# A delta-rule scan with two MLPs on one core: Gram blocks and inverses turned on chip instead of through DRAM

**Profiler page.** How to read it: one execution, slowest core, us unless ns; L and a number is a source line. 1 busy time by engine, 2 the same in 40 slices (tenths; PEclk the granted TensorE clock), 3 DMA queues, 4 the chain that set the end, 5 groups by cost and what they waited for, 6 DMA issues and landing times.

```text
span 907.7 us, 20998 instructions
## 1 busy us (share of the span) xinstructions
PE 829.9 (91%) x9148; PEld 702.9 (77%) x9148; DVE 440.8 (49%) x664; ACT 265.4 (29%) x465; POOL 262.2 (29%) x370
## 2 busy tenths in 40 slices
PE   1265779999999999999999999999999999999998
PEld 1155558878888788878888888878988888898988
DVE  8935756675666465646355444443223241323231
ACT  3111433233224223332243335441222122122221
POOL 3059608823960693078100004420000000000000
PEclk8556889999999999999999999999999999999999
DMA  7989875176445345523613052101010102020000
GB/s 191 196 167 220 182 159 130 53 167 151 115 121 109 100 116 135 109 70 80 144 46 90 11 157 69 53 27 45 27 43 18 53 1 70 1 70 0 35 1 35
DMA packets 136348, 81.00 MB, mean 89 GB/s; under 512 B 97600, under 2 KB 118080, under 8 KB 136256
## 3 DMA queue, kind: packets, MB, share of 16 engines
q1 hardware_dynamic: 133472, 77.46, 35.5%
q10 hardware_dynamic: 2784, 2.20, 0.8%
HBM read 57.90 MB, written 20.45 MB: 86 GB/s over the span
## 4 chain that ended last, share of the span: by engine, by line
PE 77%; SPq 7%; DVE 6%; POOL 5%; DMA 4%; issue 2%; ACT 1%; ACTq 0%; DVEq 0%
PE psum L73 23%; PE psum L77 23%; PE psum L74 23%; POOL sol_tmp L108 2%; POOL sol_f L114 2%; PE psum L737 2%; SPq L373 2%; SPq L415 1%; PE psum L664 1%; DVE sol_f L114 1%; PE psum L744 1%; PE psum L652 1%; PE psum L723 1%; PE psum L673 1%; PE psum L668 1%
## 5 line engine op out<-in xcount | busy, mean ns | idle before, releaser
L1058 DVE TENSOR_TENSOR sq<-relu 128x512 f32<-128x512 f32 x96 | 75.6, 788 | 126.4 <-ACT relu L1203 125.8
L108 POOL TENSOR_TENSOR sol_tmp<-sol_b,sol_f 128x31 f32<-128x31 f32 (+15 forms) x155 | 97.0, 626 | 111.2 <-DMA sol_b<-dram_b 99.4
L77 PE MATMUL psum<-x_lo,wb 128*128 128x512 f32 x324 | 126.1, 389 | 0.0
L74 PE MATMUL psum<-x_hi,wb 128*128 128x512 f32 x324 | 126.1, 389 | 0.0
L73 PE MATMUL psum<-x_hi,wb 128*128 128x512 f32 x324 | 126.0, 389 | 0.0
L73 PE MATMUL psum<-x_hi,win 128*128 128x512 f32 x288 | 116.8, 405 | 6.8 <-ACT x_hi L1193 5.4
L77 PE MATMUL psum<-x_lo,win 128*128 128x512 f32 x288 | 113.8, 395 | 2.1 <-DVE x_lo L1047 1.3
L73 PE MATMUL psum<-sq_hi,wout 128*128 128x512 f32 x288 | 114.7, 398 | 1.0 <-DVE sq_lo L1063 1.0
L1203 ACT ACTIVATE relu<-psum 128x512 f32<-128x512 f32 x96 | 57.3, 597 | 194.3 <-PE psum L77 194.2
L74 PE MATMUL psum<-x_hi,win 128*128 128x512 f32 x288 | 113.7, 395 | 0.0
L77 PE MATMUL psum<-sq_lo,wout 128*128 128x512 f32 x288 | 112.7, 391 | 0.0
(11 more groups left out here) (106 smaller groups left out, 1217.3 us busy)
## 6 DMA issues: line engine op xcount, KB each, us to landing
kz<-in_kT SPq DMA_DIRECT2D x24, 192.0 KB, 3.7
v_t<-in_vn SPq DMA_DIRECT2D x12, 384.0 KB, 3.6
qa<-in_qT SPq DMA_DIRECT2D x24, 192.0 KB, 3.7
nz<-in_kn SPq DMA_DIRECT2D x24, 192.0 KB, 4.8
x2T<-x SPq DMA_DIRECT2D x6, 768.0 KB, 4.1
x_raw<-x2T SPq DMA_DIRECT2D x6, 768.0 KB, 4.7
out_dram<-o_t SPq DMA_DIRECT2D x24, 192.0 KB, 1.9
raw_wb<-in_w SPq DMA_DIRECT2D x18, 192.0 KB, 4.3
```

The costliest lines, as they stand in the source:

```text
L74: nc.tensor.matmul(out, lhs_lo, rhs_hi, start=False, stop=False)
L77: return nc.tensor.matmul(out, lhs_hi, rhs_lo, start=False, stop=last)
L108: taken.append(linked(ops.tensor_tensor(tmp, b[:, 0:r, r:r + 1].broadcast_to(shape), f[:, r:r + 1, c0:c1].broadcast_to(shape), ALU.mult)))
L1058: nc.vector.tensor_tensor(d.sq[:], d.relu[:], d.relu[:], ALU.mult).then_inc(s.sq_ready, 1)
```

**Starting point.**

- time, median of 3 runs: 910.62 us (908.69 to 911.2)
- the profiled execution: its time, and its span: 909.55 us, 907.7 us
- PE busy: 829.9 us (91%), 9148 matmuls
- DVE, ACT, POOL busy: 440.8, 265.4, 262.2 us
- chain that ended last: PE 77%, SPq 7%, DVE 6%, POOL 5%, DMA 4%, issue 2%
- DMA: 81.00 MB in 136348 packets, 97600 of them under 512 B
- mean granted TensorE clock: 0.955 of full speed

**Computes.**

```python
def _attn_ref(q, k, v, beta) -> np.ndarray:      # 4 batches, 8 heads, 768 steps, head dim 48
    B, H, S, D = q.shape
    k_n = k / (np.linalg.norm(k, axis=-1, keepdims=True) + 1e-06)
    state = np.zeros((B, H, D, D), dtype=np.float32)
    y = np.zeros_like(q)
    for t in range(S):
        kt, vt, bt = (k_n[:, :, t], v[:, :, t], beta[:, :, t, None])
        y[:, :, t] = np.einsum('bhd,bhde->bhe', q[:, :, t], state)
        v_old = np.einsum('bhde,bhd->bhe', state, kt)
        state = state + bt[:, :, :, None] * np.einsum('bhd,bhe->bhde', kt, vt - v_old)
    return y.astype(np.float32)
...
    x = attn_out.transpose(0, 2, 1, 3).reshape(3072, 384)
    x = (np.maximum(x @ w_in, 0.0) ** 2) @ w_out                            # d_ff 2048
    h = np.maximum(np.maximum(x @ w1, x @ w2), x @ w3)                     # d_ff 768
    return h @ w_out2
```

**Modification.**

`store_blocks`, `store_beside`, `load_blocks`, `store_f` and `load_inverse` are gone with their DRAM tensors. `kk` lays the Gram blocks so that 32x32 blocks can be turned where they are, in twice as many matmuls of 32 rows. `take_blocks` turns the blocks into units by one `nc.vector.transpose`, and `take_inverse` turns the inverse back by four. The copy at the end of `substitute` is gone. In the opening, the norms of cycle 1 are made by ScalarE's squares and by small VectorE operations between the steps of the substitution, the scaling of the Gram matrices of chunks 2 and 3 goes to ScalarE, the first `qk` and `y` are done in other forms, loads stand in another order, and 5 and 8 matmuls whose results nobody reads are put in two places. The low parts of the weight pieces all go to VectorE, and the plans are new.

```diff
--- before.py
+++ after.py
...
 UPS = KF1 * CYCLES
 
 
-Plan = namedtuple("Plan", "kk_even kk_odd ks_even fd_even y_even ks_odd fd_odd y_odd sums root norms")
-FIRST_PLAN = Plan(1, 8, 11, 13, 16, 19, 21, 24, 25, 26, 28)
-LATER_PLAN = Plan(1, 4, 7, 9, 12, 15, 17, 20, 23, 26, 29)
+Plan = namedtuple("Plan", "inverse x_even kk_even gx_even kk_odd blocks ks_even fd_even y_even ks_odd fd_odd y_odd sums root norms")
+FIRST_PLAN = Plan(12, 14, 7, 16, 10, 13, 16, 18, 20, 22, 24, 26, 27, 29, 31)
+LATER_PLAN = Plan(2, 4, 5, 7, 8, 9, 10, 12, 15, 18, 20, 23, 25, 27, 30)
+LATE_SUMS, LATE_ROOT, LATE_NORMS = 1, 3, 5
+NORMS_AT = 13
 
 
...
-def substitute(eng, ops, link_sem, at, b, f, tmps, one, solved):
+def substitute(eng, ops, link_sem, at, b, f, tmps, solved, aside=None):
 
     count = [at]
 
...
         count[0] = count[0] + 1
         return count[0]
 
...
     updated = [at] * len(tmps)
     for r in range(HALF - 1, 0, -1):
         cut = (r + HALF + 1) // 2
+        if aside is not None:
+            aside(r)
         parts = [(r, HALF)] if len(tmps) == 1 else [(r, cut), (cut, HALF)] if cut < HALF else [(r, HALF)]
         taken = []
         for i, (c0, c1) in enumerate(parts):
...
         for i, (c0, c1) in enumerate(parts):
             eng.wait_ge(link_sem, taken[i])
             tmp = tmps[i][:, 0:r * (c1 - c0)].rearrange("p (j i) -> p j i", j=r)
-            updated.append(linked(ops.tensor_tensor(f[:, 0:r, c0:c1], f[:, 0:r, c0:c1], tmp, ALU.subtract)))
-        updated += updated[-1:] * (len(tmps) - len(parts))
-    eng.wait_ge(link_sem, updated[-1])
-    ops.tensor_tensor(b[:].rearrange("p i j -> p j i"), f[:], one.broadcast_to(sq), ALU.mult).then_inc(solved, 1)
+            new = ops.tensor_tensor(f[:, 0:r, c0:c1], f[:, 0:r, c0:c1], tmp, ALU.subtract)
+            if r == 1:
+                new.then_inc(solved, 1)
+            else:
+                updated.append(linked(new))
+        updated += updated[-1:] * (len(tmps) - len(updated))
 
 
...
-        "fz": ([P, PAIRS, CH], F32, 2), "f1": ([P, PAIRS, HALF], F32, 2), "kd": ([P, ROWS, CH], F32, 1),
-        "ob": ([P, PAIRS, HALF], F32, 2), "cg": ([P, PAIRS, CH], F32, 1), "y67": ([P, BATCH, STEPS, CH], F32, 1),
+        "fz": ([P, UNITS, CH], F32, 1), "f1": ([P, UNITS, HALF], F32, 1), "kd": ([P, ROWS, CH], F32, 1),
+        "cg": ([P, UNITS, CH], F32, 1), "y67": ([P, BATCH, STEPS, CH], F32, 1),
...
         def _(sp):
             def load_k(c):
                 if c > 0:
-                    sp.wait_ge(s.qk_done, c)
...
+                    sp.wait_ge(s.qk_done, max(c, 2))
                 for r in range(2):
                     sp.dma_start(by_head(d.kz[half(r, HD)]), features(kT, c, r)).then_inc(s.kz_in, 16)
 
...
-                    sp.wait_ge(s.kg_zero, 1)
+            def load_q(c):
+                if c < 2:
+                    sp.wait_ge(s.qa_zero, c + 1)
                 else:
-                    sp.wait_ge(s.kk_done, c)
-                for r in range(2):
-                    sp.dma_start(by_head(d.kg[half(r, HD)]), features(kT, c, r)).then_inc(s.kg_in, 16)
-
...
                 for r in range(2):
-                    sp.dma_start(by_head(d.qa[half(r, HD), r]), features(qT, c, r)).then_inc(s.q_in, 16)
-                    sp.dma_start(by_head(d.qa[half(1 - r, HD), r])[:, :, ROWS // 2:], late_features(qT, c, r)).then_inc(s.q_in, 16)
+                    sp.dma_start(by_head(qa_of(c)[half(r, HD), r]), features(qT, c, r)).then_inc(s.q1_in if c == 1 else s.q_in, 16)
+                    if c > 1:
+                        sp.dma_start(by_head(d.qa[half(1 - r, HD), r])[:, :, ROWS // 2:], late_features(qT, c, r)).then_inc(s.q_in, 16)
 
...
 
-            def store_blocks(c, blocks, sem):
-                for b, h in blocks:
-                    r = 64 * h + HALF * b
-                    sp.dma_start(dram_b[c // 2][c % 2, b, h].rearrange("u j i -> j u i"),
-                                 cg_of[c if c < 4 else 0][r:r + HALF, :, HALF * b:HALF * b + HALF]).then_inc(sem, 16)
-
...
-            def store_f(i):
-                sp.wait_ge(s.solved, i + 1)
-                sp.dma_start(dram_n[i].rearrange("c b s p j i -> (c b s p) j i"), d.sol_b[:]).then_inc(s.ns_stored, 16)
-                sp.dma_start(dram_f[i].rearrange("c b s p j i -> (c b s p) j i"), d.sol_f[:]).then_inc(s.fs_stored, 16)
-
...
-            store_blocks(0, BLOCKS, s.b0_stored)
-            sp.wait_ge(s.cg_ready, 2)
-            store_blocks(1, BLOCKS[:2], s.b0_stored)
-            load_blocks(0)
-            load_v(0)
-            sp.wait_ge(s.qa_zero, 1)
-            load_k_late(0)
-            load_q(0)
-            load_swapped(0)
             load_k_first(2)
             load_k_first(3)
-            store_beside(0, s.o0_stored)
-            store_beside(1, s.o0_stored)
+            load_q(0)
+            load_v(0)
             sp.wait_ge(s.nz_zero, 1)
             load_kn(0)
+            load_q(1)
+            load_swapped(0)
             load_piece(0)
+            load_v(1)
             load_piece(1)
-            load_k(1)
-            load_ob(0)
...
-            load_fz(0, [1])
-            load_f1(1)
-            load_fz(1)
-            sp.wait_ge(s.cg_ready, 4)
-            store_blocks(3, BLOCKS, s.b_stored)
-            load_blocks(1)
-            store_beside(2, s.o_stored)
-            store_beside(3, s.o_stored)
-            load_v(1)
+            load_swapped(1)
+            load_kn(1)
+            sp.dma_start(rows_of[2][:], kn[2]).then_inc(s.rows_in2, 16)
+            place_last_heads(0)
             load_piece(2)
-            sp.dma_start(rows_of[2][:], kn[2]).then_inc(s.rows_in2, 16)
-            load_k_late(1)
-            load_q(1)
-            load_kn(1)
-            load_swapped(1)
-            sp.wait_ge(s.b_stored, B_TILE)
-            sp.wait_ge(s.o_stored, O_TILE)
+            sp.wait_ge(s.ssq_ready, 3)
             load_piece(3)
-            sp.wait_ge(s.kk_done, 4)
-            load_piece(4)
-            load_kg(4)
+            load_v(2)
             load_k(2)
-            load_v(2)
-            place_last_heads(0)
             load_k_late(2)
             load_q(2)
             load_kn(2)
...
-            load_swapped(2)
-            for i in range(5, FIRST_WB):
-                load_piece(i)
-
...
+            sp.wait_ge(s.kk_done, 4)
+            sp.wait_ge(s.ks_done, 1)
+            load_piece(4)
 
             for i in range(CYCLES - 1):
-                a, g = i + 1, i + 2
-                ca, cb = 2 * a, 2 * a + 1
-                more = g <= LAST
-                if more:
-                    load_kg(2 * g + 1)
-                    sp.wait_ge(s.cg_ready, 2 * g + 1)
-                    store_blocks(2 * g, BLOCKS, s.b_stored)
-                    store_beside(2 * g, s.o_stored)
+                a = i + 1
...
                 if i > 0:
                     store_x2(i - 1)
                 else:
-                    store_f(1)
-                    load_inverse(2)
-                    load_inverse(3)
...
+                    sp.wait_ge(s.ssq_ready, 4)
+                    load_piece(5)
+                    load_piece(6)
+                    load_swapped(2)
+                    sp.wait_ge(s.x_done, 4)
+                    load_piece(7)
                 load_v(cb)
...
             def solve(g):
-                at = 2 * HALF * (g - 1)
-                pool.wait_ge(s.fs_stored, 16 * g)
+                at = (2 * HALF - 1) * (g - 1)
+                pool.wait_ge(s.f1_ready, g)
+                pool.wait_ge(s.fz_ready, 3 * g)
                 unit_matrix(pool, nc.gpsimd, s.sol_link, at, d.sol_f, zero, one)
-                pool.wait_ge(s.solb_in, 16 * (g + 1))
-                substitute(pool, nc.gpsimd, s.sol_link, at + 2, d.sol_b, d.sol_f, (d.sol_tmp[:],), one, s.solved)
+                pool.wait_ge(s.blocks_ready, g + 1)
+                substitute(pool, nc.gpsimd, s.sol_link, at + 2, d.sol_b, d.sol_f, (d.sol_tmp[:],), s.solved)
...
                         pe.wait_ge(s.cg_ready, c)
                 kz = kg_of[c] if c < 4 else d.kg
                 for j in range(ROWS):
-                    for r, h in TILES:
-                        k = kz[half(r), slot(h, j), :]
-                        last = nc.tensor.matmul(square_out(b0, r * ROWS + j, h), k, k, start=True, stop=True)
+                    for b in range(2):
+                        for r, h in TILES:
+                            k = kz[half(r), slot(h, j), :]
+                            mine = k[:, HALF * b:HALF * b + HALF]
+                            at = (r * ROWS + j) % 8 * CH
+                            out_at = bank[64 * h + HALF * b:64 * h + HALF * b + HALF, b0 + r, at:at + CH]
+                            last = nc.tensor.matmul(out_at, mine, k if b == 0 else mine.unsqueeze(1).broadcast_to([64, 2, HALF]), start=True, stop=True)
                 last.then_inc(s.kk_done, 1)
 
+            def first_qk(c, b0):
+                if c == 0:
+                    pe.wait_ge(s.q_in, 32)
```

(217 more changed lines are left out.)

231 lines of the change are left out of this document (108 added, 123 removed).

**Estimate beforehand.** TensorE, almost never idle from about 125 us, was taken as the bound, so only the opening and one hole in cycle 0 could move: 910.6 - 11 - 8 - 7 + 4 + 2, about 890 us, range 880 to 902.

**After the run.** New time over old: 1.025, so slower.

| | us |
|---|---|
| before, median of 4 runs beside it | 909.65 (908.33 to 911.2) |
| after, median of 4 runs | 931.76 (930.63 to 933.5) |
| ratio, 95% interval | 1.025 (1.0232 to 1.0268) |
| profiled span, before and after | 907.7 and 931.7 |

The change makes the kernel 2.5% slower. These are lines of the page of the kernel after: busy times, then the slices of TensorE, its granted clock and the DMA engines, now 23.3 us each.

What follows compares the result with a forecast made beforehand.

Steps and rivals of the forecast that it cites:

- The opening: Before the MLP: without the DRAM trips the joining products start near 41 us instead of 52.3, 11 us less.
- the rest of the opening: From the joining products to the first MLP product: earlier loads and new order make 44 us about 36, 8 less.
- The hole in cycle 0: MLP cycle 0: TensorE's idle 6.2 us before cycle 1's joining products vanishes, with slow matmuls behind it, 7 us less.
- The doubled Gram products: Eight later chunks: twice the matmuls in the Gram products cost at most 10 us, likely 4.
- The step that failed: Each cycle: five VectorE turns, some 7 us in which the MLP's squares wait, may leak 2 us in the sum.
- The other side: Strided turns take several us, TensorE waits for squares every cycle, Gram products cost full price: about 915 us; slower 0.04.

**Why the prediction was wrong.**

The prediction was 890 us (880 to 902), faster than the 910.6 before; the kernel takes 931.8. The main cause is that the change puts all four turns of an inverse, 8.5 us of VectorE's time, into one slot of each MLP cycle, ahead of the two VectorE copies that empty the PSUM sums of the cycle before. (A turn is one 32x32 block transpose instruction; a slot is a place in the MLP's steps where work of the scan is put in.) TensorE needs those sums free to go on, stood idle for 6.5 us in each of cycles 1 to 4 (26 us) and ran nine products behind it at half clock (2 us each time). That is the 34.4 us by which these cycles grew, and it outweighs the opening, which became 17.2 us shorter, with a further 6.7 us lost in cycle 0. With the same turns spread over four slots the kernel takes 901.3 us; with four plain reductions of about the same length in that slot, the old kernel goes from 909.6 to 935.9.

- The opening. I said that without the trips through DRAM the joining products (the first products on the inverse) start at 41 instead of 52.3 us. The inverse was ready in time for that (first turn done at 40.7), but they started at 48.6, behind a 4.8 us wait for ScalarE's scaling and 6.1 us of matmuls that nobody reads. Both stood in the diff, and I priced neither. With those matmuls and their waits taken out the joining products did start at 41.0, but the first MLP product came only 2.75 us earlier and the kernel took 929.8. With one DRAM trip put back ahead of the turns the joining products did not move at all (48.65), and yet the first MLP product came 3.7 us later and the kernel took 936.1: the trip delays VectorE's other turns and the scaling behind them. So the path that I drew, from the inverse to the joining products, was not the one that ended last; VectorE's queue behind it was. I gave the rest of the opening 36 us for 44; it took 31. That the sum came out near is luck: the MLP began 16.9 us earlier, 19 forecast.
- The hole in cycle 0. I forecast that the idle 6.2 us before the joining products would go, 7 us in all. It shrank to 1.4 us, but cycle 0 became 6.7 us longer, not shorter. VectorE has 82 us of work in it, where it had 65: all low parts of the weights, sums moved from the opening, and the turns. TensorE waited 5.7 us for `relu`, whose buffer is held until VectorE has made its square, 2.9 for keys and 2.8 for VectorE's `qa`. That the wait for `relu` comes from VectorE's order is read from the trace, not tested alone.
- The doubled Gram products. I allowed 4 us. 128 small matmuls take 1.5 to 1.6 us where 64 took 1.2 to 1.3, so some 0.3 us for each product, below what I allowed. With spread turns cycles 1 to 4 take 348.5 us for 347.2 before: 1.8 and 2.0 us more in cycles 1 and 2, 2.7 less in cycle 3, 0.2 more in cycle 4. So the new plan and the doubled products together cost little there; what makes up the single differences was not taken apart.
- The step that failed: "Five VectorE turns per cycle, some 7 us in which the MLP's squares wait, may leak 2 us through the two steps of slack." They leaked 33 to 34 us. One size in it was off: a turn took 2.0 to 2.2 us, so five are 10.5 us and not 7. A turn takes 1.22 us in plain order, 1.86 and 2.07 in the two strided orders used here, alone on the chip. But the mechanism was wrong. The slack I counted is that of the low part of the squares, which TensorE reads two steps later. Slot 2, where the diff puts the turns, stands ahead of something with next to no slack, the copies that free PSUM; they are not in the diff but stand a few lines below the slot in the kernel. With only the slot number changed from 2 to 3, behind the copies, the kernel takes 913.2 us; with only the copies moved ahead, 907.9. These give back 18.5 and 24 us. Another 8 us in cycles 1 to 4 come back only when the turns are spread (348.5 us for these cycles, 356.9 with the copies moved). Whether that is the length of the block or the earlier first turn was not separated in this kernel; in the old kernel reductions that no product waits for cost 6.7 us more in these cycles as one block behind the copies than in four slots, which speaks for the length.
- The other side. I named one: turns of several us, TensorE waiting for the squares in each cycle, 915 us. It was right that long strided turns would make TensorE wait in each cycle. It was wrong on what TensorE waits for, the freed sums and not the squares, and so 17 us too low, and I gave it a chance of 4% on no row that priced the place of the slot.

With spread turns, one turn of 128 partitions instead of two of 32, no five matmuls, and a better order in the opening and cycle 0, the kernel takes 891.8 us, 1.9% less than before (ratio 0.9814, 0.9792 to 0.9836). So turning the blocks on chip does pay, once the turns stand in the right places.

**What to carry to other kernels.**

When work goes onto an engine that is half idle, don't compare its length with the average slack: look up what stands behind it in that engine's queue, and find the one item with the least slack, here a copy that frees PSUM. Put the new work behind that item or in pieces; moving this block by one slot was worth 18.5 us, splitting it 30.5. And when a step is taken off a chain, ask what stands next on the same engine: the joining products could start 7.6 us earlier here and the MLP won 2.75. Last, "issue" in a chain of waits may hide an instruction of another engine: look at the timelines of all engines just before the restart.

**What the runs showed of the hardware.**

- VectorE's 32x32 block turn of 128x1024 float32 took 1.22 us in plain order, 1.86 us with a strided output, and 2.07 us with input and output strided. A copy went from 0.64 to 1.14 us by the same strides. 32 partitions took 1.19 us, as long as 128; 1024 bfloat16 elements took 1.19 us too. From 256 to 1024 elements (0.39 to 1.22 us) it is 1.09 ns per element. The Trainium skill, page "Vector Engine (DVE) Microarchitecture Reference", section "3.8 The reshape front-end and per-opcode configuration", gives the turn as one element per cycle in each lane, and its page "VectorE: DVE Perf Modes", section "Specifications", a clock of 0.96 GHz. From the two an estimate is 1.04 ns per element: the plain turn agrees to 5%, the strided ones took up to twice as long, and there the measurement decides.
- Behind holes of 2.7 us as behind those of 6.5 us, some nine products ran 0.43 us apart at the lower clock (mean granted clock 0.55 and 0.50), so a hole less than half as long did not save the clock. Ahead of both stood 1.2 us of 32x32 products. Behind the 1.4 us hole in cycle 0, ahead of which TensorE had run 2.4 us of small products, eight products ran 0.43 us apart as well. No run shows how much of this the small products do.
